# Attention's keys ahead of values and weight pieces, and a last output tile in two halves

## The edit

In attention, SyncE issues the queries and keys of pair n first, then the values of pair n - 1, and the weight pieces only once the keys of pair n have landed (after the last pair: once the values have). The last output tile is computed in two halves of 256 columns, in two PSUM banks, and each half is copied and stored by itself.

```diff
-                for n in range(2, PAIRS):
-
-                    sp.wait_ge(scores_ready, PB * (n - 1))
-                    load_qk(n)
-                    sp.wait_ge(o_ready, PB * (n - 1))
-                    load_v(n)
-                    for s in behind_pair(n):
-                        load_piece(sp, s)
+                for n in range(2, PAIRS + 1):
+                    if n < PAIRS:
+                        sp.wait_ge(scores_ready, PB * (n - 1))
+                        load_qk(n)
+                    if n > 2:
+                        sp.wait_ge(o_ready, PB * (n - 2))
+                        load_v(n - 1)
+                        if n < PAIRS:
+                            sp.wait_ge(qk_landed[n % 2], 32 * (n // 2 + 1))
+                        else:
+                            sp.wait_ge(v_landed[(n - 1) % 2], 16 * (n // 2))
+                        for s in behind_pair(n - 1):
+                            load_piece(sp, s)
...
-            for o in range(B * NT):
+            for o in range(B * NT - 1):
                 sp.wait_ge(y_copied, o + 1)
                 sp.dma_start(out_v[o, :, :], out_sb[:, o % 2, :]).then_inc(y_stored[o % 2], 16)
+            for k in range(2):
+                cols = slice(k * D // 2, (k + 1) * D // 2)
+                sp.wait_ge(y_copied, B * NT + k)
+                sp.dma_start(out_v[B * NT - 1, :, cols], out_sb[:, 1, cols]).then_inc(y_stored[1], 16)
             for i in range(2):
-                sp.wait_ge(y_stored[i], 16 * (B * NT // 2))
+                sp.wait_ge(y_stored[i], 16 * (B * NT // 2 + i))
...
-                act.activation(out_sb[:, o % 2, :], ps[:, 6 + o % 2, :], ACT.Copy).then_inc(y_copied, 1)
+                if o < B * NT - 1:
+                    act.activation(out_sb[:, o % 2, :], ps[:, 6 + o % 2, :], ACT.Copy).then_inc(y_copied, 1)
+                    return
+                for k in range(2):
+                    cols = slice(k * D // 2, (k + 1) * D // 2)
+                    act.wait_ge(y_ready, o + 1 + k)
+                    act.activation(out_sb[:, 1, cols], ps[:, 7 - k, cols], ACT.Copy).then_inc(y_copied, 1)
...
-                    for f in range(GB):
-                        last = three(pe, ps[:, 6 + o % 2, :], [g[:, f, t * P:(t + 1) * P] for g in gT],
-                                     [w[:, f, :] for w in wo], f == 0, f == GB - 1)
-                    last.then_inc(y_ready, 1)
+                    parts = 2 if o == B * NT - 1 else 1
+                    for k in range(parts):
+                        cols = slice(k * D // parts, (k + 1) * D // parts)
+                        if k == 1:
+                            pe.wait_ge(y_copied, o)
+                        for f in range(GB):
+                            last = three(pe, ps[:, 6 + (o + k) % 2, cols], [g[:, f, t * P:(t + 1) * P] for g in gT],
+                                         [w[:, f, cols] for w in wo], f == 0, f == GB - 1)
+                        last.then_inc(y_ready, 1)
```

## What the kernel has to compute

```python
# 1: attention with 8 global keys, a local window of 96 and a distance bias
scores = scale * q @ k.T + bias           # masked with keep = is_global | is_local
x = softmax(scores) @ v                   # (2, 768, 512)
# 2: token mixing (768 -> 256 -> 768), then channel mixing (512 -> 1536 -> 512)
u = x + (relu(x.T @ w_tok1) @ w_tok2).T
x = u + relu(u @ w_ch1) @ w_ch2
# 3: gated unit
h = relu(x @ w_in); u, v = h[..., :512], h[..., 512:]
v_s = w_spatial @ normalised(v) + b_spatial
out = (u * v_s) @ w_out                   # (2, 768, 512)
```

## Where the time went without the edit

| | before |
|---|---|
| median of 3 runs | 469.38 us |
| profiled execution, own time | 469.63 us |
| its span | 467.8 us |
| TensorE busy | 459.9 us (98%) |
| VectorE, ScalarE, GpSimd busy | 186.7, 157.2, 120.4 us |
| granted TensorE clock | 1.0 (mean of the span) |
| TensorE busy, stretch 28.35 to 46.30 us | 17.91 of 17.95 us |
| TensorE busy, stretch 46.30 to 66.00 us | 17.91 of 19.70 us |
| DMA rate in 4.00 to 12.20 us | 363 GB/s |

### Its profile

How to read it: one execution, slowest core, us unless ns; L and a number is a source line. 1 busy time by engine, 2 the same in 40 slices (tenths; PEclk the granted TensorE clock), 3 DMA queues, 4 the chain that set the end, 5 groups by cost and what they waited for, 6 DMA issues and landing times.

```text
span 467.8 us, 6889 instructions
## 1 busy us (share of the span) xinstructions
PE 459.9 (98%) x2627; PEld 396.2 (85%) x2627; DVE 186.7 (40%) x493; ACT 157.2 (34%) x407; POOL 120.4 (26%) x141
## 2 busy tenths in 40 slices
PE   8999989999999999999999999999999999999997
PEld 6778868899888888888888888888999898899985
DVE  7778877246322112411113211326882055114220
ACT  6988976356211110311112111324512123412112
POOL 7536868324222221400002200003670003300000
PEclk9999999999999999999999999999999999999999
DMA  8686690125121111000000000203000100100012
GB/s 289 228 320 229 232 341 11 29 88 187 62 67 46 45 45 46 0 1 0 1 0 0 1 0 1 67 0 125 1 1 0 69 0 1 67 1 0 1 46 90
DMA packets 14194, 32.05 MB, mean 69 GB/s; under 512 B 1616, under 2 KB 3664, under 8 KB 14160
## 3 DMA queue, kind: packets, MB, share of 16 engines
q1 hardware_dynamic: 13872, 31.33, 19.3%
q10 hardware_dynamic: 288, 0.26, 0.2%
HBM read 28.44 MB, written 3.15 MB: 68 GB/s over the span
## 4 chain that ended last, share of the span: by engine, by line
PE 90%; DMA 6%; SPq 1%; ACT 1%; issue 0%; DVE 0%; DVEq 0%; ACTq 0%
PE ps L395 26%; PE ps L396 26%; PE ps L394 26%; DMA kk<-in_k_pairs 6%; PE ps L1211 3%; PE ps L1146 3%; PE ps L1192 3%; PE ps L1161 2%; PE ps L1289 1%; ACT prob L650 1%; SPq L375 0%; SPq L449 0%; SPq L454 0%; ACT probT L658 0%; ACT out_sb L788 0%
## 5 line engine op out<-in xcount | busy, mean ns | idle before, releaser
L1057 DVE SCALAR_TENSOR_TENSOR R_l<-ps,R_h 128x512 fp32r<-128x512 f32 x36 | 24.9, 692 | 131.9 <-ACT R_h L733 131.9
L733 ACT ACTIVATE R_h<-ps 128x512 fp32r<-128x512 f32 x36 | 21.4, 595 | 131.6 <-PE ps L396 131.6
L606 POOL TENSOR_TENSOR UT_l<-xsum,UT_h 128x512 fp32r<-128x512 f32 x12 | 16.9, 1420 | 132.4 <-ACT UT_h L724 132.4
L650 ACT ACTIVATE prob<-prob,neg_max 128x256 f32<-128x256 f32 (+1 forms) x96 | 45.8, 481 | 7.7 <-DVE neg_max L892 7.7
L394 PE MATMUL ps<-R_h,wc2a 128*128 128x512 f32 x96 | 37.3, 389 | 0.0
L395 PE MATMUL ps<-R_l,wc2a 128*128 128x512 f32 x96 | 37.3, 389 | 0.0
L396 PE MATMUL ps<-R_h,wc2a 128*128 128x512 f32 x96 | 37.3, 389 | 0.0
L892 DVE CUSTOM_DVE_ANT_0 prob<-ps,bias 128x256 f32<-128x256 f32 (+1 forms) x96 | 32.8, 397 | 5.7 <-PE ps L1161 5.7
L396 PE MATMUL ps<-wsp_h,Vn_l 128*128 128x384 f32 x96 | 32.1, 334 | 0.0
L394 PE MATMUL ps<-wsp_h,Vn_h 128*128 128x384 f32 x96 | 32.1, 334 | 0.0
L395 PE MATMUL ps<-wsp_l,Vn_h 128*128 128x384 f32 x96 | 32.1, 334 | 0.0
(11 more groups left out here) (155 smaller groups left out, 1118.3 us busy)
## 6 DMA issues: line engine op xcount, KB each, us to landing
vv<-in_v_pairs SPq DMA_DIRECT2D x8, 704.0 KB, 5.1
kk<-in_k_pairs SPq DMA_DIRECT2D x7, 704.0 KB, 7.8
staged<-in_moe_w_ch SPq DMA_DIRECT2D x19, 256.0 KB, 2.7
out<-out_sb SPq DMA_DIRECT2D x12, 256.0 KB, 2.0
qT<-in_q_pairs SPq DMA_DIRECT2D x7, 384.0 KB, 5.9
staged<-in_moe_w_spatial SPq DMA_DIRECT2D x9, 256.0 KB, 2.7
staged<-in_moe_w_in SPq DMA_DIRECT2D x8, 256.0 KB, 2.6
staged<-in_moe_w_tok SPq DMA_DIRECT2D x6, 256.0 KB, 5.8
```

Of the source, the lines that this page charges most:

```text
L606: pool.tensor_tensor(u, xsum[:, i % 2, :], UT[0][:, d, bass.ds(c * CH, CH)].bitcast(F32), ALU.subtract).then_inc(x2_lo, 1)
L650: act.activation(p, p, ACT.Exp, bias=neg_max[:, i % 2, u, h:h + 1], scale=-1.0, accum_out=den[:, n % 2, j, u, h:h + 1]).then_inc(probs_rea ...
L733: act.activation(R[0][:, f % 3, :], ps[:, 4 + f % 4, :], ACT.Relu).then_inc(ring_hi, 1)
L1057: dve.scalar_tensor_tensor(out=R[1][:, f % 3, :], in0=ps[:, 4 + f % 4, :], scalar=0.0, in1=R[0][:, f % 3, :].bitcast(F32), op0=ALU.max, op ...
```

## Forecast, written ahead of the run

Attention was taken as bound by TensorE, busy nearly always except where odd pairs' keys land late. From 469.4 us, 2.6 for the waits and 0.1 for the last tile were subtracted, giving 466.7 us, range 465.8 to 468.5.

## Measured

The kernel now needs 0.74% less time.

The changed kernel takes 466.05 us (median of four runs, 465.69 to 466.10); the kernel before, measured beside it, 469.27 us (four runs, 468.27 to 470.41). The ratio is 0.9926, with a 95% interval of 0.9908 to 0.9944: 3.2 us less by the medians, 3.5 us by the ratio.

A forecast was written before the change was run, and what follows sets the result against it.

The forecast's parts named there:

- the last tile: End of kernel, in halves: matmuls maybe 0.3 us more, copy 0.60 to about 0.4, store perhaps 0.3 sooner; net 0.1 to 0.2.
- the three waits: Attention, late keys of odd pairs: about 0.5, 0.2 and 1.9 us over undisturbed batches, together 2.6 us, to be saved.
- two undisturbed score batches: Attention on TensorE: two score batches back to back take 1.93 us when their keys are there.
- keys late by their place in SyncE's order: Attention: last odd keys, buffer free at 53.37, issued at 57.48 behind a values wait and two weight pieces; earlier issue cures it.
- The values' price: Attention: odd pairs' values, behind the next keys' 1.8 MB (about 5 us), land near 34.5 us, asked for near 36.5.
- The slower outcome: Attention: values of two odd pairs land some 3 us late, pieces behind delay the split; about 472.5 us, chance of slower 0.05.

The follow-up runs named there:

- the first four experiments: Beside the kernel before (470.17 us): changed kernel again 465.88; load order alone 466.04; changed kernel without holding pieces back 465.66; pieces held back, values before next keys 473.34.

## Review

### Why the prediction was right about the direction and short in size

**The main cause** of the 3.2 us (469.27 to 466.05 us) is the removal of three TensorE waits in attention. At three places the keys of an odd pair of heads landed 0.67, 0.33 and 2.06 us after TensorE asked for them, 3.06 us in all; after the change TensorE was busy in 51.00 of the 51.00 us from 15 to 66 us. With the new order of loads alone and the last tile whole, the kernel took 466.04 us, beside 465.88 us for the full change and 470.17 us for the kernel before on the same chip.

**The step that fell short** is the size of the terms: the prediction took 2.6 us for the three waits, by setting each against 1.93 us for two undisturbed score batches, and 0.1 us for the last tile. The traces show 3.06 us, with 1.79 us for the two batches, and 0.3 to 0.4 us. The mechanism, keys late by their place in SyncE's order, held.

**Where the keys lost their time.** The prediction said that the keys were late through their place in SyncE's order, behind a wait for values and two weight pieces. That was right, but it named the two together. One of them is enough: with keys still behind the wait for values and only the two pieces moved from ahead of the keys to behind them, the kernel took 465.88 us (ratio 0.9934 to the kernel before). With keys ahead of values and the pieces sent at once, it took 465.66 us, but there too the pieces no longer stood in front of the keys; what the wait for values costs alone is open. So the smallest part of the change that was seen to carry the gain is to take two 256 KB weight pieces out from in front of the keys: counted from the issue of the values just ahead of them, the last odd keys then went out after 0.85 us (54.44 to 55.29) instead of 1.80 (55.68 to 57.48), and landed in 6.5 us instead of 8.5; these 3.0 us cover a lateness of 2.1. This fits what the Trainium skill says in "DMA: Bandwidth & Descriptors", section "Queues, rings and completion order": on each DMA engine descriptors are consumed in ring order. The 2.0 us shorter landing with 0.5 MB less ahead agrees in its direction, and is more than the 1.4 us that 0.5 MB take at the 363 GB/s of the opening stretch. That rest was not isolated, and is no more than what landings scatter by: the values of pair 3 took 7.4 us in one profiled execution of the changed kernel and 5.5 us in another.

**The size of the waits.** The prediction put them at 2.6 us, taking 1.93 us as what two score batches cost when nothing is late. That figure differs from the right one in two ways, as two more rows of PE's timeline before the change show:

```profile
26.85 1.13 PE L1161 MATMUL ps<-kk,qT 64*128 64x256 f32 x8
...
51.38 2.00 PE L1161 MATMUL ps<-kk,qT 64*128 64x256 f32 x16
```

First, 1.93 us is the chain's figure, and it was set against durations of the timeline, where the same couple takes 2.00 us. Second, that couple lies inside one pair. The couples that waited cross into a new pair, whose first query tile has one key block instead of two (of 16 recorded matmuls four are 128 wide, in the others none), and take 1.79 us in the timeline once nothing is late. So the reference was 0.14 us too long, 0.21 by the shapes less 0.07 by the views, and each of the three terms came out about that much too small: 0.5, 0.2 and 1.9 us against 0.67, 0.33 and 2.06.

Nor can the lateness be read from TensorE's idle time. The rows show 0.40 us idle at the first of these waits and 1.78 us at the third. But the first batch of a couple is recorded for 1.13 us, while the second, when its keys are there, starts 1.79 - 0.93 = 0.86 us after it. Each wait costs 0.27 us more than the idle time shown: 0.40 + 0.27 = 0.67, and 1.78 + 0.27 = 2.05.

**The values' price.** The prediction had the values of odd pairs, now behind the next keys, land at about 34.5 us and be asked for at 36.5. Those of pair 3 were issued at 28.34 and landed after 7.4 us, at 35.7; TensorE reached them at about 36.4 (values start at 35.42 in the chain, about 1 us of another batch first). The mechanism was right, no wait arose, but of 4.8 us in hand before the change (landed 32.8, asked for 37.6) only some 0.6 us was left there. Most of the miss is scatter: in the second profiled execution of the changed kernel they took 5.5 us and landed at 33.6. The slower outcome that the prediction named did not come; its sum, 469.4 + 6 - 2.7, is 472.7 and not 472.5 us.

**The last tile.** Predicted gain 0.1 to 0.2 us; the traces show 0.3 to 0.4. The matmuls cost 0.16 us more (24 in 2.88 us for 12 in 2.72), not 0.3, since they stood 0.12 us apart. The copy fell from 0.60 to 0.38 us, and from the issue of the last store to the end of the span it took 2.2 us (461.39 to 463.6) instead of 2.5 (465.27 to 467.8), both as forecast. The times can't confirm it: with the whole tile the median was only 0.16 us higher, inside the spread of the runs.

**The total.** 2.6 + 0.1 us were forecast, which gave 466.7 us; the terms as measured are 3.1 + 0.35, about 3.4 us, between the 3.2 us of the medians and the 3.5 us of the ratio. The profiled spans differ by more (4.2 us) because the opening loads happened to land 0.55 us earlier in the changed kernel's profiled execution. In the profiled execution of the kernel with the new order and the whole tile that second batch started at 12.21 us, beside 12.19 in the kernel before, so this is not the change's. The 0.2 us in the last turn of attention stay unexplained.

### What to carry to other kernels

When a load is late in a queue that is served in its program's order, first look at what was put in front of it that nobody needs yet: here moving two 256 KB pieces behind the keys gave a ratio of 0.9934, beside 0.9926 for the full change. Putting an issuer on a wait for a landing in order to keep the queue clear is dangerous, for everything behind it then waits too. Where keys already went ahead of values it brought nothing (465.88 us with it, 465.66 without). Where the values and the next keys stood behind it, the kernel took 473.34 us (ratio 1.0041 to the kernel before), and with that one line removed 465.88 us (0.9934). To size a wait, compare with an undisturbed stretch of the same shapes, in the same view, and not only of the same line and count.

### What the runs showed of the hardware that was not expected

A long wait cost more than itself. In the kernel whose SyncE waited for each pair's keys before issuing pieces, values and the next keys, TensorE did next to nothing between about 64.5 and 69.0 us. The granted clock was still 1.00 from 65.5 to 66.5 us, 0.62 in the next microsecond and 0.50 from 67.5 to 69.0, all with TensorE idle. When it started again the clock was 0.50, the lower of its two levels (1.2 instead of 2.4 GHz), for the whole of the next 4.4 us. The batch of scores and the transposes behind it took from 69.01 to 73.41 us, 4.40 us, where they take 0.93 + 1.46 = 2.39 us at full clock: 2.0 us more, on top of 4.5 us idle. This agrees with the Trainium skill, "TensorE: Matmul & The Clock Gate", section "HAM oscillation — how this bites in real kernels", where a wait for DMA leaves TensorE throttled at the start of the next work. The 1.8 us wait of the kernel before was not followed by such a stretch: its granted clock was 1.00 from 66 to 73 us.

This may also be why the kernel before scatters. On the chip of the first four experiments its 13 executions took 468.4 to 475.6 us. The four that took 472.8 us or more had a mean granted clock of 0.993 to 0.996, all the others 1.000. Of the ten executions of the kernel with the added wait, eight had a mean below 1 (0.989 to 0.996). The changed kernel's four runs there lay within 465.4 to 466.3 us at 1.000. That a longer wait for keys dropped the clock in those four is argued from the one trace above, not shown, since none of the four was profiled.
